# Attention, dense layer and experts on one core: queries, keys and values laid out by the host

### What does this kernel compute?

```python
# q, k, v: (4, 8, 576, 64) float32
scores = q @ k.T / sqrt(64)                    # per batch and head
kth = the 32nd largest score of each row
attn = softmax(where(scores >= kth, scores, -1e9))
x = (attn @ v), heads side by side             # (2304, 512)
h = x @ w_in                                   # (512, 2048)
x = (h * cos(h)) @ w_out                       # (2048, 512)
# 8 experts, the one of the largest gate for each token
e = argmax(x @ w_gate)
out = softmax_gate[e] * sigmoid(x @ w_output_gate)[e] * (relu(x @ w1[e]) @ w2[e])
```

### Which lines change?

The host hands over queries and keys with the head dimension first, queries of the straddling tiles in zero-filled blocks, and values in blocks with the remainder of 64 tokens as a fifth, zero-filled one. The kernel loads them in place: one load for each pair of heads and batch, for each tile of queries one. The turns, their copies, the buffers between, and the zeroing of the blocks are gone; the score matmuls wait for the loads themselves. A load of keys now waits until the old keys' last scores are made, since they go to the same place. All four pairs of keys of the first batch are loaded ahead of the values.

```diff
@@ -72,22 +72,9 @@
     return (st.p, st.p + 1) if st.packed else (st.p,)
 
 
-FIRST = {(b, p): min(s for s, st in enumerate(STEPS) if st.b == b and p in pairs_of(st)) for b in range(B) for p in range(HP)}
 FINAL = {(b, p): max(s for s, st in enumerate(STEPS) if st.b == b and p in pairs_of(st)) for b in range(B) for p in range(HP)}
 
 
-def keys_turned(s):
-
-    out = [(0, s + 1)] if s + 1 < HP else []
-    for b in range(1, B):
-        out += [(b, p) for p in range(HP) if FINAL[b - 1, p] == s]
-    return out
-
-
-def queries_turned(s):
-    return s // 4 + 1 if s % 4 == 2 and s // 4 + 1 < NT else None
-
-
 def block_at(s):
 
     return [(m, s - (8 * m + 8 + LAG)) for m in range(FULL) if 0 <= s - (8 * m + 8 + LAG) < 10]
...
@@ -206,14 +186,11 @@
         slot_off = sb("slot_offset", [P, SLOTS + 2])
 
         att = ctx.enter_context(ExitStack())
-        KR = sb("k_rows", [P, 2, KB + 1, 2 * D], stack=att)
-        QR = sb("q_rows", [P, 2, DM], stack=att)
         KT = sb("k_T", [P, HP, S + REM], stack=att)
         QT = sb("q_T", [P, 2, HP, P], stack=att)
 
         QB = sb("q_T_blocks", [P, 2, HP, P], stack=att)
-        VE = sb("v_rows", [P, HP, KB, 2 * D], stack=att)
-        VR = sb("v_left", [P, HP, 2 * D], stack=att)
+        VA = sb("v_rows", [P, HP, KB + 1, 2 * D], stack=att)
         SS = sb("scores", [P, 3, 2, S], stack=att)
         WK = sb("scores_left", [P, 2, S], stack=att)
         TOP = sb("tops", [P, 3, 2, TOPK], stack=att)
...
@@ -262,46 +239,29 @@
         ids_loaded = [sem(f"ids_loaded{i}") for i in range(4)]
 
 
-        q_pieces = [2 if t % 9 == 4 else 1 for t in range(NT)]
-        ld_q_at = [16 * sum(q_pieces[i] for i in range(t % 2, t + 1, 2)) for t in range(NT)]
-
         block = ctx.enter_context(nc.Block())
 
         @block.sync
         def _(sp):
             def load_keys(b, p):
-                i = p % 2
-                if b > 0 or p >= 2:
-                    bb, pp = (b, p - 2) if p >= 2 else (b - 1, p + 2)
-                    sp.wait_ge(s["small_filled"], SMALL["k", bb, pp, 1] + 1)
-                for h in range(2):
-                    sp.dma_start(KR[:, i, 0:KB, h * D:(h + 1) * D],
-                                 k[b, 2 * p + h, 0:KB * P, :].rearrange("(j p) d -> p j d", p=P)).then_inc(ld_k[i], 16)
-                sp.dma_start(KR[0:REM, i, KB, :].rearrange("p (h d) -> p h d", h=2),
-                             k[b, 2 * p:2 * p + 2, KB * P:S, :].rearrange("h p d -> p h d")).then_inc(ld_k[i], 16)
+                if b > 0:
+                    sp.wait_ge(s["scores_done"], FINAL[b - 1, p] + 1)
+                sp.dma_start(KT[:, p, :], k_T[b, p]).then_inc(ld_k[p], 16)
 
             def load_values(b, p):
                 if b > 0:
                     sp.wait_ge(s["small_filled"], SMALL["o", FINAL[b - 1, p]] + 1)
-                for h in range(2):
-                    sp.dma_start(VE[:, p, :, h * D:(h + 1) * D],
-                                 v[b, 2 * p + h, 0:KB * P, :].rearrange("(j p) d -> p j d", p=P)).then_inc(ld_v[p], 16)
-                    sp.dma_start(VR[h * D:(h + 1) * D, p, h * D:(h + 1) * D], v[b, 2 * p + h, KB * P:S, :]).then_inc(ld_v[p], 16)
+                sp.dma_start(VA[:, p, :, :].rearrange("p j n -> p (j n)"), v_blocks[b, p]).then_inc(ld_v[p], 16)
 
             def load_queries(t):
-                i = t % 2
                 if t >= 2:
-                    sp.wait_ge(s["small_filled"], SMALL["q", t - 2] + 1)
+                    sp.wait_ge(s["scores_done"], 4 * (t - 2) + 4)
                 g, r = divmod(t, 9)
                 if r == 4:
-                    sp.dma_start(QR[0:64, i, :].rearrange("p (h d) -> p h d", h=H),
-                                 q[2 * g, :, S - 64:S, :].rearrange("h p d -> p h d")).then_inc(ld_q[i], 16)
-                    sp.dma_start(QR[64:P, i, :].rearrange("p (h d) -> p h d", h=H),
-                                 q[2 * g + 1, :, 0:64, :].rearrange("h p d -> p h d")).then_inc(ld_q[i], 16)
+                    sp.dma_start(QB[:, :, :, :].rearrange("p c a n -> p (c a n)"), q_mixed[g]).then_inc(ld_q[t % 2], 16)
                 else:
-                    row = r * P if r < 4 else 64 + (r - 5) * P
-                    sp.dma_start(QR[:, i, :].rearrange("p (h d) -> p h d", h=H),
-                                 q[2 * g + (r > 4), :, row:row + P, :].rearrange("h p d -> p h d")).then_inc(ld_q[i], 16)
+                    sp.dma_start(QT[:, t % 2, :, :].rearrange("p a n -> p (a n)"),
+                                 q_tiles[8 * g + r - (r > 4)]).then_inc(ld_q[t % 2], 16)
 
             def store_rows(t):
                 sp.wait_ge(s["dense_emptied"], y_fill(t))
@@ -309,12 +269,11 @@
 
             load_keys(0, 0)
             load_queries(0)
-            load_keys(0, 1)
+            for p in range(1, HP):
+                load_keys(0, p)
             for p in range(HP):
                 load_values(0, p)
             load_queries(1)
-            load_keys(0, 2)
-            load_keys(0, 3)
             sp.dma_start(win, w_in.rearrange("(k p) f -> p k f", p=P)).then_inc(s["ld_win"], 16)
             sp.dma_start(WG[:, :, 0:E], w_gate.rearrange("(k p) e -> p k e", p=P)).then_inc(s["ld_wg"], 16)
             sp.dma_start(WG[:, :, E:2 * E], w_ogate.rearrange("(k p) e -> p k e", p=P)).then_inc(s["ld_wg"], 16)
@@ -331,21 +290,17 @@
             for st in range(LOOP):
                 for b in range(1, B):
                     for p in range(HP):
-                        if p < 2 and FINAL[b - 1, p] - 3 == st:
+                        if FINAL[b - 1, p] == st:
                             load_keys(b, p)
                         if FINAL[b - 1, p] + LAG == st:
                             load_values(b, p)
-                if st % 4 == 0 and 2 <= st // 4 + 2 < NT:
+                if st % 4 == 3 and st // 4 + 2 < NT:
                     load_queries(st // 4 + 2)
                 for m, i in block_at(st):
                     if i == 6:
                         store_rows(2 * m)
                     if i == 7:
                         store_rows(2 * m + 1)
-                for b in range(1, B):
-                    for p in range(2, HP):
-                        if FINAL[b - 1, p - 2] == st:
-                            load_keys(b, p)
 
             sp.wait_ge(s["late_filled"], len(LATE_BANK))
             load_expert(0, 0)
@@ -379,16 +334,12 @@
             const(pool.affine_select(out=ident[:], in_=ident[:], compare_op=ALU.not_equal, fill=1.0,
                                      base=0, pattern=[[-1, P]], channel_multiplier=1))
             pool.wait_ge(s["const_ready"], 2)
-            const(pool.memset(VR[0:D, :, D:2 * D], 0.0))
-            pool.wait_ge(s["const_ready"], 3)
-            const(pool.memset(VR[D:2 * D, :, 0:D], 0.0))
-            pool.wait_ge(s["const_ready"], 4)
             const(pool.memset(half_pi[:], math.pi / 2))
             const(pool.memset(factors[:, 0:1], -SCALE))
             const(pool.memset(factors[:, 1:2], BIG))
             const(pool.memset(tri[:], 1.0))
             const(pool.memset(ones[:], 1.0))
-            pool.wait_ge(s["const_ready"], 9)
+            pool.wait_ge(s["const_ready"], 7)
             const(pool.affine_select(out=tri[:], in_=tri[:], compare_op=ALU.is_gt, fill=0.0,
                                      base=0, pattern=[[1, P]], channel_multiplier=-1))
             exact = dict(allow_small_or_imprecise_dtypes=True)
@@ -401,10 +352,6 @@
             const(pool.memset(table_init[:, :, 1], 0))
             const(pool.iota(table_init[:, :, 0], [[0, ROWS // P]], base=NOBODY, channel_multiplier=0))
             pool.wait_ge(s["const_ready"], n_const[0])
-            pool.memset(QB[0:D, :, :, D:2 * D], 0.0).then_inc(s["blocks_zeroed"], 1)
-            pool.wait_ge(s["blocks_zeroed"], 1)
-            pool.memset(QB[D:2 * D, :, :, 0:D], 0.0).then_inc(s["blocks_zeroed"], 1)
-            pool.wait_ge(s["blocks_zeroed"], 2)
             pool.dma_start(table.rearrange("(p s) w -> p s w", p=P), table_init[:]).then_inc(s["table_written"], 16)
 
             def consts(u):
@@ -575,20 +522,6 @@
                     act.wait_ge(s["small_filled"], SMALL["t", t - 2] + 1)
                 copy(YN[:, t % 2, :], HO[:, t % BLOCK, :]).then_inc(s["dense_emptied"], 1)
 
-            def copy_keys(b, p):
-                copy(KT[:, p, REM:S], small(("k", b, p, 0))).then_inc(s["small_emptied"], 1)
-
-                copy(KT[:, p, :].rearrange("p (x n) -> p x n", n=REM)[:, 0:KB * 2 + 2:KB * 2 + 1, :],
-                     small(("k", b, p, 1))[:, 0:REM].unsqueeze(1).to_broadcast([P, 2, REM])).then_inc(s["small_emptied"], 1)
-
-            def copy_queries(t):
-                if t % 9 == 4:
-                    two = small(("q", t)).rearrange("p (a b n) -> p b a n", a=HP, b=2)
-                    copy(QB[0:D, :, :, 0:D], two[0:D, :, :, :])
-                    copy(QB[D:2 * D, :, :, D:2 * D], two[D:2 * D, :, :, :]).then_inc(s["small_emptied"], 1)
-                else:
```

(94 more changed lines are left out.)

### Where does the old version spend its time?

The page is one execution under the profiler, slowest core; times in us unless marked ns, Lnnn a source line. Parts: engine busy times, 40 slices in busy tenths (PEclk is TensorE's granted clock), DMA queues, the critical chain, the costliest instruction groups (busy, mean ns, idle before and its releaser), DMA issues. The chain is left out here.

```text
span 1342.1 us, 17904 instructions
## 1 busy us (share of the span) xinstructions
PE 1239.6 (92%) x5898; PEld 796.9 (59%) x5899; DVE 844.1 (63%) x1690; ACT 642.4 (48%) x1084; POOL 555.7 (41%) x626
## 2 busy tenths in 40 slices
PE   4567999999999999999999998996699999999996
PEld 2446757858758668577677585673344444444443
DVE  6999997898998999987989988052111111111110
ACT  3545776775866867767758667240011111111110
POOL 2544563664754655745647546135112111121120
PEclk9667999999999999999999999997799999999998
DMA  8301011101011100100200000030423444251000
GB/s 237 121 9 26 9 26 27 34 9 34 9 34 27 26 25 1 34 17 19 52 17 1 17 1 1 16 126 17 146 82 116 153 151 153 93 194 44 21 7 1
DMA packets 81836, 71.49 MB, mean 53 GB/s; under 512 B 62266, under 2 KB 62266, under 8 KB 81248
## 3 DMA queue, kind: packets, MB, share of 16 engines
q1 hardware_dynamic: 76192, 60.86, 14.1%
q0 software_dynamic: 5568, 9.65, 2.3%
HBM read 62.97 MB, written 11.45 MB: 55 GB/s over the span
## 5 line engine op out<-in xcount | busy, mean ns | idle before, releaser
L740 DVE MAX8 tops<-scores_left 128x8 f32<-128x576 f32 x432 | 304.3, 745 | 0.0
L1010 PE MATMUL dense_banks<-weights,h_T 128*128 128x512 f32 x512 | 236.0, 604 | 8.3 <-POOL h_T L440 8.3
L420 POOL TENSOR_TENSOR probs<-scores,probs 128x576 f32<-128x576 f32 x144 | 216.9, 1528 | 64.2 <-ACT probs L531 63.6
L999 PE MATMUL dense_banks<-x_T,weights 128*128 128x256 f32 x1024 | 234.5, 382 | 0.0
L742 DVE MATCH_REPLACE8 scores_left<-tops,scores_left 128x576 f32<-128x576 f32 x288 | 211.5, 741 | 0.0
L999 PEld LDWEIGHTS dense_banks<-x_T,weights 128*128 128x128 f32 x1024 | 189.8, 190 | 34.6 <-issue 11.0
L1152 PE MATMUL dense_banks<-weights,expert_h_T 128*128 x400 | 183.9, 593 | 0.0
L1133 PE MATMUL score_banks<-weights,x_gathered_T 128*128 x400 | 182.9, 601 | 1.0 <-DVE x_gathered_T L888 1.0
L1010 PEld LDWEIGHTS dense_banks<-weights,h_T 128*128 128x128 f32 x512 | 93.6, 192 | 112.5 <-issue 99.4
L740 DVE MAX8 tops<-scores 128x8 f32<-128x576 f32 x144 | 101.6, 746 | 68.7 <-ACT scores L545 68.6
L893 DVE COPY expert_h_T<-dense_banks 128x512 f32<-128x512 f32 x25 | 17.3, 691 | 186.2 <-PE dense_banks L1143 186.2
(11 more groups left out here) (164 smaller groups left out, 1593.7 us busy)
## 6 DMA issues: line engine op xcount, KB each, us to landing
weights<-in_moe_w SPq DMA_DIRECT2D x16, 2048.0 KB, 10.9
y_rows<-y_rows_sb SPq DMA_DIRECT2D x18, 256.0 KB, 2.0
k_rows<-in_k SPq DMA_DIRECT2D x32, 128.0 KB, 2.8
q_rows<-in_q SPq DMA_DIRECT2D x16, 256.0 KB, 3.1
v_rows<-in_v SPq DMA_DIRECT2D x32, 128.0 KB, 2.3
weights<-in_moe_w_in SPq DMA_DIRECT2D x1, 4096.0 KB, 13.3
weights<-in_moe_w_out SPq DMA_DIRECT2D x1, 4096.0 KB, 23.2
k_rows<-in_k SPq DMA_DIRECT2D x16, 32.0 KB, 2.9
```

What stands on the lines that cost most here:

```text
L420: nc.gpsimd.tensor_tensor(ex, SS[:, u % 3, i, :], ex, ALU.subtract).then_inc(s["masked_done"], 1)
L740: V.max(top, src).then_inc(s["tops_done"], 1)
L999: last = MM(HO[:, f % 2, 0:BT], win[:, kd, f * P:(f + 1) * P], XT[:, m % 2, kd, :], start=kd == 0, stop=kd == KD - 1)
L1010: last = MM(HO[:, t, :], HS[:, f, t * P:(t + 1) * P], wout[:, f, :], start=f == 0, stop=f == NF - 1)
```

### How fast was the old version?

| | before |
|---|---|
| median of 3 runs, us | 1334.43 |
| profiled execution, span, us | 1342.1 |
| TensorE busy, us (share) | 1239.6 (92%) |
| VectorE busy, us (share) | 844.1 (63%) |
| ScalarE busy, us (share) | 642.4 (48%) |
| GpSimd busy, us (share) | 555.7 (41%) |
| DMA packets, and MB moved | 81836, 71.49 |

### What did the forecast say?

VectorE was taken to bound the kernel until about 120 us, then TensorE, with VectorE close behind. 1334.4 - 20 (turns) + 4 (given back to VectorE) - 3 (start) = 1315.4 us; predicted 1315 us, range 1305 to 1326.

### What happened to the run time?

Faster: a run takes 1.8% less time than it did.

The kernel takes 1309.4 us after the change (median of 4 runs, 1309.15 to 1311.28) against 1334.2 us before it (4 runs, 1331.54 to 1334.92): a ratio of 0.9819, 95% interval 0.9807 to 0.9832, 24.8 us saved.

What follows compares the result with a forecast made beforehand.

Steps and rivals of the forecast that it cites:

- Twelve key turns at 1.10 us, 13.1 us: TensorE-bound stage: taking twelve key turns, copy waits included, off TensorE's order saves 13.1 us of the 20 us.
- Fourteen query turns at 0.49 us, 6.9 us, less 4 us given back: TensorE-bound stage: removed query turns save 6.9 us; 4 us given back as VectorE's heavy hidden-row steps set the pace.
- The start, 3 us, carried on whole: Kernel start: matmuls begin near 5 us, function-table load partly showing; 3 us gained, all carried on.
- VectorE is the limit until about 120 us: Before dense blocks overlap attention: VectorE's top-k passes bind, busy 38.7 of 40 us between 60 and 100 us.
- The strongest way to the other side: Dense steps: VectorE's chain limits, TensorE's low clock lasts 10 to 15 us longer; about 1339 us, slower given 0.03.
- Fewer and larger loads: Whole kernel: nothing waits for DMA for long, so fewer, larger loads matter only at the start.

### Why was the prediction right?

**The main cause.** The kernel is 24.8 us faster (1309.4 against 1334.2 us), most of it because the turns of keys and queries, and TensorE's waits for the copies between them, are out of TensorE's order, which sets the pace of most steps once dense blocks are woven in. By the start of ScalarE's score copies in the two traces, the last attention step (71) comes 23.5 us sooner: 3.4 us of it are there at the first step, as keys and queries land ready for use, 3.2 come up to step 16, and 16.9 in the full stage, steps 16 to 71. With turns of a constant put back alone, their results copied by nobody, the changed kernel took 1323.4 us, 14.0 more. With ScalarE's copies put back alone, 22.3 us of work, it took 1309.7, 0.3 more. With the keys' turns and copies both put back it took 1327.0, with those of the queries 1320.1.

**The time and the direction.** 1315 us was forecast, 1305 to 1326; 1309.4 was measured. The gain was 24.8 us where 19 were expected. The terms in turn:

- *Twelve key turns at 1.10 us, 13.1 us.* Right in size. Four key turns fall in each of three stretches of the full stage, and there the changed kernel gains 5.19, 3.66 and 4.76 us, 13.6 in all. One query turn lies in each stretch, worth 0.4 to 0.5 us, so about 12.2 us are the keys'. More than half of this is not TensorE's work: two pairs of heads held its order for 2.19 us with their copies and for 1.13 without. The two small PSUM banks alternate, so the next fill waits until ScalarE has emptied one. TensorE's waits at key turns before the change, between 120 and 790 us (total, times, longest):

```profile
PE small_banks L924 <- ACT x_T L565: 2.8, 2, 1.5
PE small_banks L921 <- ACT k_T L579: 2.0, 4, 0.6
```

  Over the whole full stage the real turns cost 16.9 us and the constant ones 9.5. The copies cost nothing there when nobody waited for them, so the 7.4 us between are put down to the hand-overs: 7.1 of them lie in the stretches with key turns, and the two rows above hold 4.8 us of them as waits of TensorE. The Trainium skill says in "TensorE: Matmul & The Clock Gate", section "Part 4: PE-mode transpose", that the output of a transpose goes to PSUM and has to be copied after; the trace agrees, with the turn in small_banks and ScalarE's copy of 0.59 us behind it, and adds what matters here, that much of the cost is in the waiting.

- *Fourteen query turns at 0.49 us, 6.9 us, less 4 us given back since VectorE would set the pace more often.* The mechanism held, the loss was over-sized. Thirteen of the fourteen lie in the full stage, 6.4 us by that price; with the query turns put back alone the stage grew by 4.45 us, so some 1.9 us are given back where 4 were allowed. About every second turn of the queries pays. The other ones stand ahead of a step in which VectorE also reduces the hidden rows. The score copy behind such a turn, and VectorE's first pass over those scores, before the change and after it (start us, length, engine, line, tiles):

```profile
355.03 1.12 ACT L545 COPY scores<-score_banks 128x1152 f32<-128x1152 f32 x1
356.21 1.41 DVE L740 MAX8 tops<-scores 128x8 f32<-128x576 f32 x2
```

```profile
341.66 1.12 ACT L492 COPY scores<-score_banks 128x1152 f32<-128x1152 f32 x1
343.43 1.40 DVE L667 MAX8 tops<-scores 128x8 f32<-128x576 f32 x2
```

  The copy is 13.37 us earlier, VectorE's pass only 12.78: VectorE was still busy with its last step, and the 0.59 us go no further. TensorE meets it one step on. Its matmuls there, before the change:

```profile
369.90 3.60 PE L1010 MATMUL dense_banks<-weights,h_T 128*128 128x512 f32 x8
373.33 0.39 PE L985 MATMUL small_banks<-probs_T,v_left 128*128 128x128 f32 x2
```

  and after it:

```profile
356.53 3.60 PE L921 MATMUL dense_banks<-weights,h_T 128*128 128x512 f32 x8
360.45 0.49 PE L896 MATMUL small_banks<-probs_T,v_rows 128*128 128x128 f32 x2 [0.33 <-ACT probs_T L500]
```

  From the start of the step's last eight output matmuls to the product with the values it is 3.43 us before (369.90 to 373.33), and 3.92 us after (356.53 to 360.45), with a new wait of 0.33 us for the copied probabilities. TensorE's waits between 120 and 790 us (total, times, longest) tell the same, first before, then after the change:

```profile
PE dense_banks L1010 <- POOL h_T L440: 6.0, 4, 1.5
```

```profile
PE dense_banks L921 <- POOL h_T L387: 8.0, 6, 1.5
PE small_banks L896 <- ACT probs_T L500: 1.3, 4, 0.3
```

  The last row, four times 0.3 us, has no counterpart before, and none in the kernel with the queries' turns put back; with only the keys' turns put back it is there (1.2 us, 4 times). So it comes with the absence of the query turns.

- *The start, 3 us, carried on whole.* Right: VectorE begins 3.42 us sooner, at 9.58 us, with the function-table load of 1.28 us now in view, as forecast. With the first load held back so that VectorE began 5.67 us later, the score copy of step 71 came 5.84 us later.

- *"VectorE is the limit until about 120 us", so the turns there were priced at nothing.* This holds only up to step 5, near 60 us: three key turns and a query turn fall there, and the lead stays 3.43 us. Between steps 5 and 16 the changed kernel gains another 3.2 us, and with nothing but turns put back it loses 3.3 us by step 16, at a start that is not later. About 2.0 of the 3.2 us are the query turns of steps 6, 10 and 14 (0.95, 0.5 and 0.6 us by the times of the score copies), of which only the last was priced. The other 1.2 us are two steps in which the changed kernel's trace had the high clock for a part and that of before had not. How such steps fall differs from execution to execution, so these 1.2 us are not shown to be the change's: with no turn in TensorE's order either, the trace with ScalarE's copies put back is 1.1 us later at step 16 than the changed kernel's, and the one with the values loaded as before 0.4 us earlier. VectorE's busy share of 38.7 of 40 us hid that, at the low clock, the order of TensorE and ScalarE is just a little longer than VectorE's passes. From the timeline before, all engines (PEld is TensorE's loading of weights):

```profile
110.82 1.12 ACT L545 COPY scores<-score_banks 128x1152 f32<-128x1152 f32 x1 [1.96 <-PE score_banks L949]
...
111.97 1.42 DVE L740 MAX8 tops<-scores 128x8 f32<-128x576 f32 x2 [0.20 <-ACT scores L545]
112.00 1.97 PE L961 MATMUL score_banks<-ident,probs 128*128 128x128 f32 x8 [1.22 <-ACT scores L545]
...
118.48 0.72 PEld L930 LDWEIGHTS small_banks<-ident,q_rows 128*128 128x128 f32 x4 [0.33 <-issue]
118.60 0.27 ACT L565 COPY x_T<-small_banks 128x128 f32<-128x128 f32 x1 [2.80 <-PE small_banks L988]
119.53 1.47 PEld L949 LDWEIGHTS score_banks<-k_T,q_T 64*128 64x128 f32 x8 [0.33 <-issue]
...
121.78 1.12 ACT L545 COPY scores<-score_banks 128x1152 f32<-128x1152 f32 x1 [1.55 <-PE score_banks L949]
```

  The step before took 10.00 us from score copy to score copy (100.82 to 110.82), and VectorE waits 0.20 us for the copy at its end. When a query turn lies in the order, as at 118.48, the next scores start 1.05 us later (119.53 in place of 118.48), and the step takes 10.96 us. The changed kernel saves these 0.96 us there and loses 0.46 of them again one step on.

- *The strongest way to the other side, a TensorE with more holes that is granted its low clock for 10 to 15 us longer.* Did not happen. After the change the first dense matmuls start at 115.12 us and the granted clock is 1.00 in the window of 120 to 125 us; over 100 to 820 us it is 0.99 in both kernels, and TensorE stays busy 703.7 of 720 us.

So the 5.8 us missing from the sum are these: 2.6 us ahead of step 16, 1.2 of them the clock's; 2.4 us of the fourteen query turns, 5.3 us for the 2.9 forecast; 0.4 us at the start; and 1.3 us by which the timed gain exceeds that of the traces at step 71, which no trace places. The keys' turns, at 12.2 for 13.1 us, go 0.9 us the other way. The time stayed in the range, but what limits the steps ahead of the dense blocks was told wrong.

**Fewer and larger loads** brought nothing of themselves that shows. With the values alone loaded as before, 17,000 more packets, the kernel took 1310.7 us, 1.3 more, which is less than the interval of 0.2% (2.6 us) resolves; the loads of keys and queries were not tested apart from their turns. The Trainium skill, "DMA: Bandwidth & Descriptors", section "Specifications", has 512 B as the least transfer for the full rate, and by that rule the old loads, with 62266 of 81836 packets under that size, were slow ones. The time from issue to landing shows little of it: a tile of queries, 256 KB both times, took 3.1 us before and 3.0 after. Outside the first step no engine of the changed kernel waits for a load of queries, keys or values.

**Not settled.** The runs with key turns and with query turns put back add up to 28.3 us where the whole is 24.8. Each of them brings back most of the start's 3.4 us alone (2.3 and 3.1 us at the first score copy), which counts 2.0 us twice. In the full stage their traces add up to 20.3 us where the whole is 16.9, and two spells of low clock in the first, some 3.7 us, cover that; ahead of step 16 they add up to 1.1 us less than the whole. How often such spells fall in the timed runs no run shows.

### What carries over to other kernels?

Price a piece of work in the order of the engine that sets the pace, from the row before it to the row after it, waits for its hand-overs included: two key turns were 1.13 us of matmuls and 2.19 us of order, while 22 us of copies on an engine with slack cost 0.3 us. Then ask for each place who is next in line: where another engine is as late, the gain comes back as a new wait one step on. A busy share of 97% on one engine does not show that the others are off the path; compare the period of a step with that engine's work in it (10.00 us against 9.8 here).

### What did the runs show of the hardware?

The clock row of the page can be wrong at the beginning of a trace. Its first two slices, up to 65 us, show 9 tenths or more of full clock for the changed kernel, but the same group of eight turns of the probabilities took 1.97 us at 57.61 and 1.09 us at 66.93, and the score group between them 1.61 us where it takes 2.29 at the low clock:

```profile
57.61 1.97 PE L872 MATMUL score_banks<-ident,probs 128*128 128x128 f32 x8 [1.22 <-ACT scores L492]
...
64.10 1.61 PE L860 MATMUL score_banks<-k_T,q_T 64*128 64x288 f32 x8
...
66.93 1.09 PE L872 MATMUL score_banks<-ident,probs 128*128 128x128 f32 x8 [1.22 <-ACT scores L492]
```

That is close to the ratio of the two levels, 1.2 and 2.4 GHz, so the engine was at the low one at 57.61. In the kernel with the values loaded as before the window of 87 to 90 us still shows 1.00, while the same group at 87.64 took 1.97 us. The duration of a repeated group is the safer clock.

Where in a step the high clock falls decides what it is worth. The two steps in which it took in a part of the scores or of the products with the values took 9.32 and 9.24 us in place of 10.00. Where it took in only the eight turns of the probabilities (1.09 us at 86.41 and 96.41), the steps took 10.00 all the same, since TensorE then waits 2.65 us for the copy of those probabilities.

A low spell of the clock in the midst of the busy stage cost 1.7 us where it fell (5.40 in place of 3.70 us for eight output matmuls, with only the keys' turns put back), right after TensorE had waited 1.55 us for a hand-over. The kernel before waited as long at the same place (1.55 us) and kept its clock, so that wait alone does not decide it.

One profiled execution can hold a stop that no timed run has: here 7 us in which ScalarE waits for something "remote", around 925 us, in a span of 1342.1 us where the timed runs took at most 1334.9. Times by step place it in a part that the change does not touch.
